# Scores of a tile next to the values of the preceding one in TensorE's order, and joins as one operation

## The diff under test

In blocks 1 to 6 the sites of all steps are placed anew: scores of tile 1 and values of tile 0 now share site 9, scores of tile 2 and values of tile 1 share site 16, with scores first. The values go to columns 256 to 511 of the two banks s_ps, beside the scores, and their wait on s_free is for the own tile's scores only. VectorE's row maximum of tiles 1 and 2 waits for the preceding tile's values as well. The two ScalarE operations of each join, one per half, become one of twice the elements. The router's dot products move to other sites.

```diff
-ATTENTION = attention_at((2, 5, 7, 6, 9, 11, 12, 13, 17, 18), (8, 10, 13, 12, 16, 18, 18, 20, 23, 24),
-                         (13, 15, 19, 17, 22, 24, 24, 25, 27, 28))
-DOTS = (4, 5, 5, 6, 7, 7, 8, 10, 10, 11, 13, 15, 16, 17, 19, 19, 20, 21, 21, 22, 22, 23, 25, 25, 26, 26, 27)
+ATTENTION = attention_at((1, 3, 5, 4, 8, 9, 10, 13, 16, 17), (9, 10, 12, 12, 15, 16, 17, 20, 23, 24),
+                         (16, 18, 19, 20, 22, 24, 24, 25, 27, 28))
+DOTS = (4, 5, 5, 6, 7, 7, 8, 10, 11, 11, 12, 13, 14, 14, 15, 15, 18, 18, 19, 19, 21, 21, 22, 23, 25, 26, 27)
...
         def values_bank(B, j):
+            if by_dma(B):
+                return s_ps[:, :, HP * WIN:HP * WIN + HP * HD]
...
-                        pe.wait_ge(s_free, T + 2 if by_dma(B) and j < BT - 1 else T + 1)
+                        pe.wait_ge(s_free, T + 1)
...
                 elif step == "join":
-                    for t in range(2):
-                        act.activation(both[:, :, t], halvesT[:, t, :], ACT.Copy).then_inc(joined, 1)
+                    act.activation(both, halvesT[:, :, :].rearrange("p t n -> p n t"), ACT.Copy).then_inc(joined, 2)
...
                 elif step == "x_join":
-                    for t in range(2):
-                        act.activation(both[:, :, :, t], x_halvesT[:, t, :].rearrange("p (c n) -> p c n", n=P),
-                                       ACT.Copy).then_inc(x_joined, 1)
+                    act.activation(both, x_halvesT[:, :, :].rearrange("p t (c n) -> p c n t", n=P), ACT.Copy).then_inc(x_joined, 2)
...
                 if step == "scores":
                     dve.wait_ge(s_full, T + 1)
+                    if by_dma(B) and j > 0:
+                        dve.wait_ge(v_full, T)
```

## What the kernel has to compute

```python
scores = scale * np.matmul(q_c, k_full.transpose(0, 1, 3, 2))   # 32 queries x 64 keys per head and chunk
a = np.exp(scores - np.max(scores, axis=-1, keepdims=True))
a = a / (np.sum(a, axis=-1, keepdims=True) + 1e-09)
out[:, :, c_start:c_end] = np.matmul(a, v_full)
...
h = x @ w_in                       # 3072 x 512 by 512 x 2048
y = (h * np.cos(h)) @ w_out        # by 2048 x 512
...
# y + gate * (relu(y @ w1[e]) @ w2[e]) for tokens with y @ w_skip > 0, e the best of 8 by y @ w_gate
```

## Where the time went without the edit

| what | value |
|---|---|
| time, median of 3 (lowest, highest) | 801.75 us (800.84, 802.5) |
| the profiled execution: its time, its span | 801.05 us, 799.4 us |
| TensorE products, busy | 785.2 us (98%) |
| TensorE weight loads, busy | 694.8 us (87%) |
| VectorE, busy | 609.3 us (76%) |
| ScalarE, busy | 540.1 us (68%) |
| GpSimd, busy | 76.7 us (10%) |
| mean granted TensorE clock | 0.999 |

### Its profile

One profiled execution on the slowest core, in us unless ns is written; L12 is line 12 of the kernel. 1 busy time (PEld: TensorE's weight loads), 2 busy tenths in 40 slices (PEclk: granted clock), 3 DMA queues, 4 the chain that ended last, 5 costly groups with the idle time before them and its releaser, 6 DMA issues. The chain is left out here.

```text
span 799.4 us, 18159 instructions
## 1 busy us (share of the span) xinstructions
PE 785.2 (98%) x7218; PEld 694.8 (87%) x7218; DVE 609.3 (76%) x1378; ACT 540.1 (68%) x950; POOL 76.7 (10%) x96
## 2 busy tenths in 40 slices
PE   7999999999999999999999999999999999999997
PEld 4888888888888898888888988889888889999996
DVE  4677787977897888879788977888956788765563
ACT  3777668868877788688688777884466554554341
POOL 1100000010001000100100020001032431212100
PEclk9999999999999999999999999999999999999999
DMA  7932455316324441633153245305008697556300
GB/s 283 384 126 67 139 152 132 87 25 181 94 67 76 129 115 41 146 120 87 16 188 96 66 60 141 80 15 185 0 14 305 199 400 290 203 181 223 126 16 29
DMA packets 81022, 105.59 MB, mean 132 GB/s; under 512 B 47519, under 2 KB 47519, under 8 KB 80800
## 3 DMA queue, kind: packets, MB, share of 16 engines
q1 hardware_dynamic: 77440, 98.03, 39.6%
q0 software_dynamic: 3488, 6.30, 2.4%
HBM read 80.52 MB, written 17.00 MB: 122 GB/s over the span
## 5 line engine op out<-in xcount | busy, mean ns | idle before, releaser
L979 PE MATMUL h_ps<-xT_hi,in_hi 128*128 128x384 f32 x512 | 175.3, 342 | 0.1
L979 PE MATMUL h_ps<-xT_hi,in_lo 128*128 128x384 f32 x512 | 172.8, 337 | 0.0
L979 PE MATMUL h_ps<-xT_lo,in_hi 128*128 128x384 f32 x512 | 171.9, 336 | 0.0
L993 PE MATMUL y_ps<-out_hi,g_hi 128*128 128x512 f32 x384 | 153.3, 399 | 0.3 <-DVE g_lo L1591 0.3
L993 PE MATMUL y_ps<-out_lo,g_hi 128*128 128x512 f32 x384 | 151.5, 394 | 0.0
L993 PE MATMUL y_ps<-out_hi,g_lo 128*128 128x512 f32 x384 | 151.4, 394 | 0.0
L1499 DVE CUSTOM_DVE_ANT_0 products<-x,w_rep 128x512 bf16<-128x512 f32 x189 | 129.8, 687 | 2.9
L1298 ACT ACTIVATE us<-us 128x384 f32<-128x384 f32 x128 | 67.3, 526 | 77.6 <-DVE us L1587 77.1
L979 PEld LDWEIGHTS h_ps<-xT_hi,in_hi 128*128 128x128 f32 x512 | 96.2, 188 | 5.9 <-DVE xT_lo L1479 0.3
L979 PEld LDWEIGHTS h_ps<-xT_lo,in_hi 128*128 128x128 f32 x512 | 96.2, 188 | 4.1
L1274 ACT ACTIVATE us<-h_ps 128x384 f32<-128x384 f32 x128 | 61.8, 483 | 51.1 <-PE h_ps L979 49.7
(11 more groups left out here) (215 smaller groups left out, 1379.2 us busy)
## 6 DMA issues: line engine op xcount, KB each, us to landing
raw_b<-w SPq DMA_DIRECT2D x32, 512.0 KB, 7.1
raw_a<-w SPq DMA_DIRECT2D x32, 512.0 KB, 7.1
k_sb<-qk SPq DMA_DIRECT2D x22, 512.0 KB
v_sb<-v SPq DMA_DIRECT2D x22, 512.0 KB, 3.5
x_mid<-x SPq DMA_DIRECT2D x24, 256.0 KB, 5.8
out<-x SPq DMA_DIRECT2D x24, 256.0 KB, 6.3
q_sb<-qk SPq DMA_DIRECT2D x22, 256.0 KB
in_raw<-w_in SPq DMA_DIRECT2D x4, 1024.0 KB, 7.0
```

What stands on the lines that cost most here:

```text
L979: last = pe.matmul(h_ps[:, f % 2, 0:BN], w[:, dc, f * P:(f + 1) * P], x[:, half, dc, :], start=(n == 0), stop=(n == 3 * DC - 1))
L993: last = pe.matmul(y_ps[:, j, :], g[:, f % RING, j * P:(j + 1) * P], w[:, f, :], start=(f == 0 and n == 0), stop=(f == FT - 1 and n == 2))
```

## Expected

The prediction took TensorE to set the time, its products busy for 98% of the span. From 801.75 us it took 3.6 for junctions and 0.2 for waits, added 0.5 for joins: about 798.5 us, range 796.6 to 802.0.

## Timing with the edit

The edit cost 1.3% of the run time.

The changed kernel takes 811.18 us (median of 6, 809.83 to 812.82) against 801.62 us before (median of 6 beside it): ratio 1.0126, 95% interval 1.0113 to 1.0138, 9.6 us slower. The forecast was 798.5 us in a range of 796.6 to 802.0. The profiled execution took 810.79 us, its span is 809.1 us.

A forecast was written before the change was run, and what follows sets the result against it.

The forecast's parts named there:

- That TensorE sets the time: Where the change acts, TensorE's products are busy for 98% of the span; the question is what leaves its order and whether waits enter.
- VectorE and ScalarE have slack: Beside TensorE, VectorE is busy 76% and ScalarE 68%, so both were taken to have slack.
- the 0.7 us longer wait of its row maximum: VectorE's row maximum now waits for the values set too, 0.7 us more, which its slack should take.
- The saving of a junction: Twelve values sets in blocks 1 to 6 move beside scores, saving 0.3 to 0.4 us each, 3.6 to 4.8 us; 3.6 taken.
- The waits of scores that were to go: TensorE's scores waited 0.6 us between 20 and 610 us; part goes, 0.2 us in the sum.
- The joins: Values come soon after their join in blocks 1 to 6; waits of a few tenths likely in some blocks, 0.5 us charged.
- The way to the other side: Earlier exp with two table loads and late joins hold TensorE 1 us in each of six blocks, near 804 us; slower 0.10.
- The single join: One ScalarE operation per join instead of two saves ScalarE time that lies on no path; nothing in the sum.

## Review

### Why the prediction was wrong

The kernel took 811.2 us, 9.6 more than before, where 798.5 and a gain were forecast. The change sets pairs of small jobs side by side in TensorE's order: a set of scores and a set of values, 64 small products each. The dense layer's down products use g_hi and g_lo, the high part (made by ScalarE) and the low part (made by VectorE) of h * cos(h). Each of blocks 1 to 6 has 16 steps f, and a step has two places ("sites", 2f and 2f + 1) for pieces of the attention and of the router.

**Main cause.** Two waits for g_lo enter TensorE's order in each of six blocks, 0.57 and 0.80 us by the starts of its products, together 8.2 us. They aren't the price of setting scores beside values; they come from what had to move for the pairs to meet. The longer one, for g_lo of step 9, is ScalarE's: the exp of tile 2 with its two table loads moved three sites later, right ahead of halves and x_halves (the splitting of the exponentials and of x into 16-bit halves), and all of it now stands in one crowd ahead of g_hi. With x_halves of one tile put one site later the kernel took 806.3 us instead of 811.2, and this wait was gone from every block. The shorter one, for g_lo of step 5, is VectorE's: a row sum stands ahead of g_lo, as it did before, but TensorE now comes about 1 us or more earlier, since a scores set that stood between the two down products has left for its pair (4.2 us from one to the next instead of 5.2 to 5.6). With the row sum put one site later as well this wait was gone, though the time stayed at 804.9 us, for the reason given under the joins.

**That TensorE sets the time, and that what counts is its own order and the waits that enter it:** right. Its busy time hardly moved (785.2 to 787.3 us).

**"VectorE and ScalarE have slack":** the step that failed. It was read from busy shares of 76% and 68%. Slack has to be read per place: g_hi and g_lo of step f must be there when the up product of step f + 2 ends, and between two of these ends lie 4.2 us of TensorE's time, or 5.2 where a set stands between them, so a set that is moved shifts these deadlines too. The forecast looked at this only for the joins and charged 0.5 us in all; the two g_lo waits stood at nothing in its sum and measured 8.2 us. That VectorE would take the 0.7 us longer wait of its row maximum without loss isn't separated by any run.

**The saving of a junction (one set directly behind another), 0.3 to 0.4 us:** too high. That a set between large products costs about 1.0 us in all was right, but it was divided wrongly: 0.3 us was put down to the exit, which takes 0.1, and 0.60 to the set's own work, from the pitch of its loads, which takes 0.78. So the second set of a pair takes 0.78 us, not 0.6 to 0.7, a junction saves 0.2 and twelve save 2.4 us.

**The waits of scores that were to go, put at 0.2 us:** too small. By the starts of products two blocks before the change took 0.6 us more than the others with such a wait in them, and these 1.2 us went.

**The joins** (ScalarE puts the halves together again once DMA has turned them, and the values product waits for it): the direction was right and the size too small. In the changed kernel they cost 1.9 us of waiting in two blocks, and 1.4 us more as the granted clock fell to 0.58 over 4 us behind the longer wait. The cause of the late landing is the order of the DMA queue: with the turn of tile 0 issued ahead of the six stores, in a kernel with the row sum and x_halves moved, the time went from 804.9 to 802.2 us and no turn took more than 3.1 us to land, against 6.6 in the kernel beside it and 6.0 in the changed kernel. The margin behind the join of tile 1 is too small as well. Once the step-5 wait was taken away, TensorE came earlier and six waits of about 0.63 us for that join appeared. That is why moving the row sum too (804.9 us, ratio to the kernel before 1.0053), or halves and row sum together (806.1 us, 1.0065), gave no gain that can be told from noise over moving x_halves alone (806.3 us, 1.0057).

**The way to the other side** that the forecast named, exp with its table loads and late joins holding up TensorE by 1 us per block, 804 us, was the right kind. It named the wrong exp: no wait of TensorE stands at the earliest one (site 3), the exp of tile 2 made the crowd. The loss per block was 1.4 us from the two g_lo waits alone, and its chance was set at 1 in 10.

**The single join** was rightly left out of the sum: alone in the kernel before it gave 800.6 us against 801.0, interval of the ratio 0.9977 to 1.0004.

Added up, by the starts of TensorE's products: 8.2 us for the two waits, about 1.2 more in the down products right behind them (0.1 each), some 3.4 for the joins and the clock, and 1.0 for a longer scores set at site 1, less 2.4 for the junctions and 1.2 for the waits that went. That is some 10 us, against 9.9 by the lengths of blocks 1 to 6.

What stays open: the scores set at site 1 takes 1.01 us in most blocks where a set elsewhere takes 0.79, some 1.0 us in all, with no wait that the profile names. The change also moved the router's dot products on VectorE, and no run tells their part in the crowds there from that of the row sum. No run was made of a placement that keeps the pairs and has no wait left, so whether pairs can win their 2.4 us here isn't shown; the nearest one took 802.2 us with six waits of 0.63 us in it.

### What to carry to other kernels

In a pipeline with one full engine, a busy share of the others says nothing on whether a piece may move: lay out the engine's own order from one deadline to the next and add up what now stands ahead of it, table loads included. A job moved within the full engine's own order moves the deadlines of the others as well. A placement that shifts several engines' work at once should be split; one wait taken away here uncovered another, so a single repair that gains nothing doesn't clear its suspect. And cost a merged block by what it adds next to its like, not by the pitch inside it: here that was 0.78 us of 1.0.

### What the runs showed of the hardware

- Behind the wait of 1.6 us in the changed kernel TensorE's granted clock was 0.58 over 4 us, so this wait cost nearly twice its length (1.6 and 1.4 us). With the row sum and halves moved it was 0.57 and 0.61 behind waits of 2.05 and 1.70 us, with x_halves moved 0.67 behind one of 1.71. But it stayed at 1.00 behind a wait of 2.19 us for the same join with the row sum and x_halves moved, behind waits of 1.36 and 1.62 us with all three moved, and around two of the waits of under a microsecond (203.7 and 223.1 us). The length of the wait alone doesn't tell whether a drop follows.
- A table load took 1.28 us, and the next operation started 1.29 us after its begin (195.91 and 197.20). The Trainium skill, "ScalarE: Activation LUTs", section What ACT_TABLE_LOAD costs, gives 1283 ns for the load and about 1380 ns of drain, 2.66 us for a switch. The trace agrees on the load; no drain of that size shows around it here, so in this order a switch cost 1.3 us.
- One 16-bit copy of 1024 elements that reads two rows 512 apart and writes them in turn took 1.18 us, two copies of 512 that write every second element 0.78 each.
- A DMA turn of 256 KB landed 2.7 to 3.1 us after its issue when it was issued ahead of the queue's stores, and up to 6.0 us after it (6.6 in another kernel) behind six stores of 256 KB.
